# A causal convolution feeding a gated layer: the first tile's seven tap products are turned and summed by TensorE

## The diff under test

Tile 0's six sums on VectorE are left out. Each of its seven products lies in one of four buffers; TensorE transposes every product as soon as it is there, and the seven transposes add up in PSUM: four of 128x128 a product for features 0 to 127, and four for features 64 to 191, of which the upper 64 are used. The product after the fourth waits until TensorE has turned the one four before it. The 14 matmuls that ran during the convolution, with unused results, are left out. The remaining 64 features are split by one instruction each instead of two. Pair 0's x is one strip, in which tile 1 reads its first six positions where tile 0's x lies; tile 1's own part is loaded ahead of w2 and without separate loads of its earlier positions; w2 is loaded and cast in halves, and one split of w1 stands a chunk later.

```diff
-        x_in = [sb(f"x_in{i}", [P, (PAD + TI) * D], F32) for i in range(2)]
+        x_strip = sb("x_in", [P, 2 * (PAD + TI) * D], F32)
+        x_in = [x_strip[:, i * (PAD + TI) * D:(i + 1) * (PAD + TI) * D] for i in range(2)]
...
-        FIRST_X = 16 * (1 + HALO_DMAS)
+        FIRST_X = [16 * (1 + HALO_DMAS), 16]
...
+        def times_tap(eng, dst, first, i, k):
+
+            heads = x_strip[:, first * D:(first + TI) * D].rearrange("p (i h g) -> p i h g", i=TI, h=H)
+            weights = taps[:, TI * i:TI * (i + 1), :, k]
+            return eng.tensor_tensor(dst[:].rearrange("p i (h g) -> p i h g", h=H), heads,
+                                     weights.unsqueeze(3).to_broadcast([P, TI, H, G]), ALU.mult)
+
+        def product(k):
+
+            return [acc, *tap_x][k % 4]
+
+        def conv_instruction(eng, pair, i, n):
 
             what, k, _ = STEPS[n]
             tap = tap_x[k % 3]
             if what == "x":
-                dst = acc if k == 0 else tap
-                heads = x_in[i][:, k * D:(k + TI) * D].rearrange("p (i h g) -> p i h g", i=TI, h=H)
-                weights = taps[:, TI * i:TI * (i + 1), :, k]
-                return eng.tensor_tensor(
-                    dst[:, rows].rearrange("p i (h g) -> p i h g", h=H), heads[:, rows],
-                    weights[:, rows].unsqueeze(3).to_broadcast([P, rows.stop - rows.start, H, G]), ALU.mult)
+                first = TI if static(pair) and (pair, i) == (0, 1) else i * (PAD + TI)
+                return times_tap(eng, acc if k == 0 else tap, first + k, i, k)
             dst, cols = {"+": (acc, slice(0, D)), "main": (attn_main, slice(0, P)),
                          "rem": (attn_rem, slice(P, D))}[what]
-            return eng.tensor_tensor(dst[:, rows], acc[:, rows, cols], tap[:, rows, cols], ALU.add)
+            return eng.tensor_tensor(dst[:], acc[:, :, cols], tap[:, :, cols], ALU.add)
...
-                sp.dma_start(x_in[t][:, (PAD - TI * t) * D:], x_rows[:, 0:(TI * (t + 1)) * D]).then_inc(x_loaded[t], 16)
+                sp.dma_start(x_strip[:, (PAD + TI * t) * D:(PAD + TI * (t + 1)) * D],
+                             x_rows[:, TI * t * D:TI * (t + 1) * D]).then_inc(x_loaded[t], 16)
+
+            def load_w2(half):
+
+                chunks = slice(half * W2_SPLIT, (half + 1) * W2_SPLIT)
+                sp.dma_start(w2_raw[:, chunks], w_out.rearrange("(c p) d -> p c d", p=P)[:, chunks])\
+                    .then_inc(w2_loaded[half], 16)
 
...
             first_x(0)
             sp.wait_ge(halo_zero, 1)
             for b in range(2):
-                halo_of_batch(sp, 0, b)
+                halo_of_batch(sp, b)
             load_w1(0)
             load_w1(1)
-            sp.dma_start(w2_raw[:], w_out.rearrange("(c p) d -> p c d", p=P)).then_inc(w2_loaded, 16)
+            first_x(1)
+            load_w2(0)
             load_w1(2)
-            first_x(1)
-            sp.wait_ge(halo_zero, 2)
-            for b in range(P // PER_BATCH):
-                halo_of_batch(sp, 1, b)
-            halo_of_ends(sp, 1)
             load_w1(3)
+            load_w2(1)
             load_gen(1)
...
-                sp.wait_ge(conv_step, CONV * (2 * pair + i + 1))
-                sp.dma_start(x_in[i][:], x_rows[:, bass.ds((2 * pair + 2 + i) * TI * D - PAD * D, (PAD + TI) * D)])\
+                sp.wait_ge(conv_step, CONV * (2 if static(pair) and pair == 0 else 2 * pair + i + 1))
+                sp.dma_start(x_in[i], x_rows[:, bass.ds((2 * pair + 2 + i) * TI * D - PAD * D, (PAD + TI) * D)])\
...
+                elif static(pair) and (pair, i) == (0, 0):
+                    act.copy(a_rem[0][REM:P], bank[REM:P]).then_inc(a_hi_done, APARTS - 1)
...
+            def w2_parts_hi(half):
+
+                chunks = slice(half * W2_SPLIT, (half + 1) * W2_SPLIT)
+                act.wait_ge(w2_loaded[half], 16)
+                act.copy(w2_parts[:, chunks, 0], w2_raw[:, chunks]).then_inc(w2_hi_done, 1)
+
             act.wait_ge(spark_set, 1)
             act.activation(spark[:], spark[:], ACT.Exp)
             act.wait_ge(halo_zero, 1)
             for b in range(2, P // PER_BATCH):
-                halo_of_batch(act, 0, b)
-            halo_of_ends(act, 0)
+                halo_of_batch(act, b)
+            halo_of_ends(act)
             exp(0)
             w1_parts_hi(0)
             w1_parts_hi(1)
-            act.wait_ge(w2_loaded, 16)
-            act.copy(w2_parts[:, :, 0], w2_raw[:]).then_inc(w2_hi_done, 1)
             for half in range(2):
                 a_parts_hi(0, 0, half)
+            w2_parts_hi(0)
             for s in range(2):
                 sigmoid(s, s)
                 hidden_hi(s, s)
-                w1_parts_hi(2 + s)
+            w1_parts_hi(2)
 
...
-                    if first and k in (3, 5):
-                        w1_parts_hi(4 + (k - 3) // 2)
+                    if first and k in (2, 3, 5):
+                        w1_parts_hi({2: 3, 3: 4, 5: 5}[k])
+                    if first and k == 4:
+                        w2_parts_hi(1)
...
+                    if static(pair) and (pair, i) == (0, 0):
+                        dve.tensor_tensor(a_rem[0][0:REM], bank[REM:P], a_rem[0][REM:P].bitcast(F32),
+                                          ALU.subtract).then_inc(a_lo_done, APARTS - 1)
+                        return
...
+            def first_products():
+
+                dve.wait_ge(x_loaded[0], FIRST_X[0])
+                dve.wait_ge(smax_step, SMAX)
+                for k in range(K):
+                    if k >= 4:
+                        dve.wait_ge(part_turned, k - 3)
+                    times_tap(dve, product(k), k, 0, k).then_inc(conv_step, 1 if k < K - 1 else CONV - K + 1)
+
...
-                dve.wait_ge(w2_hi_done, 1)
+                dve.wait_ge(w2_hi_done, q + 1)
...
-            for n in range(CONV):
-                conv(0, 0, n)
+            first_products()
             w1_parts_lo(0)
             for half in range(2):
                 a_parts_lo(0, 0, half)
             w1_parts_lo(1)
 
-            FIRST_FILL = [("w2", 0, 0), ("w1", 1, 2), ("w1", 3, 3), ("w1", 5, 4), ("w2", 6, 1), ("w1", 8, 5)]
+            FIRST_FILL = [("w2", 0, 0), ("w1", 2, 2), ("w1", 3, 3), ("w1", 5, 4), ("w2", 6, 1), ("w1", 8, 5)]
 
...
-            def warm():
-
-                pe.matmul(y_ps[:, 0], w1_hi[:, 0, 0, 0:P], w1_hi[:, 0, :, 0:2 * P],
-                          start=True, stop=True, skip_group_check=True)
-
-            pe.wait_ge(w1_hi_done, 1)
-            for n in range(CONV - 8, CONV - 1):
-                pe.wait_ge(conv_step, n)
-                for _ in range(2):
-                    warm()
+            def turn_sum():
+
+
+                for k in range(K):
+                    pe.wait_ge(conv_step, k + 1 if k < K - 1 else CONV)
+                    for b in range(TI):
+                        mm = pe.matmul(turn_ps[:, b * P:(b + 1) * P], product(k)[:, b, 0:P], ident[:],
+                                       start=(k == 0 and b == 0), stop=(k == K - 1), is_transpose=True,
+                                       skip_group_check=True)
+                    if k == K - 1:
+                        mm.then_inc(turned, 1)
+                    for b in range(TI):
+                        mm = pe.matmul(up_ps[2][:, b * P:(b + 1) * P], product(k)[:, b, D - P:], ident[:],
+                                       start=(k == 0 and b == 0), stop=(k == K - 1), is_transpose=True,
+                                       skip_group_check=True)
+                    mm.then_inc(turned if k == K - 1 else part_turned, 1)
+
             pe.wait_ge(ident_done, 1)
-            turn(0, 0, 0)
-            turn(0, 0, 1)
+            turn_sum()
             pe.wait_ge(w1_lo_done, 1)
             first_up()
             up(1, 0, 1)
```

More of the change, by code:

```diff
@@ L130, in dynamic_conv_glu_kernel @@
         w1_loaded = [sem(f"w1_loaded{i}") for i in range(len(GROUPS))]
-        w2_loaded = sem("w2_loaded")
+        w2_loaded = [sem(f"w2_loaded{i}") for i in range(2)]
         halo_zero = sem("halo_zero")
@@ L144, in dynamic_conv_glu_kernel @@
         conv_step = sem("conv_step")
+        part_turned = sem("part_turned")
         turned = sem("turned")
@@ L213, in dynamic_conv_glu_kernel @@
         assert len(STEPS) == CONV
-        def conv_instruction(eng, i, n, rows):
+        def times_tap(eng, dst, first, i, k):
[6 more added lines that the diff above has]
+        def conv_instruction(eng, pair, i, n):
             what, k, _ = STEPS[n]
@@ L219, in conv_instruction, with halo_of_batch, halo_of_ends @@
             if what == "x":
-                dst = acc if k == 0 else tap
-                heads = x_in[i][:, k * D:(k + TI) * D].rearrange("p (i h g) -> p i h g", i=TI, h=H)
-                weights = taps[:, TI * i:TI * (i + 1), :, k]
-                return eng.tensor_tensor(
-                    dst[:, rows].rearrange("p i (h g) -> p i h g", h=H), heads[:, rows],
```

(21 more changed lines are left out.)

## The computation

```python
# x (4, 4096, 192), weight_gen (4, 4096, 8, 7)
w = softmax(weight_gen, axis=-1)               # with max subtracted, sum + 1e-9
x_pad = concatenate([zeros(B, 6, 192), x], 1)
x_unf = x_pad[:, s + k, :]                     # (B, S, 7, 8 heads, 24)
a = einsum('bshk,bskhg->bshg', w, x_unf)       # weighted sum of seven shifted x
a = a.reshape(16384, 192)
gate = sigmoid(a @ w_gate)                     # w_gate (192, 1536)
val = a @ w_val                                # w_val  (192, 1536)
out = (gate * val) @ w_out                     # w_out  (1536, 192)
```

## The kernel as it stood

| | before |
|---|---|
| time, median of 3 | 1354.23 us (1353.93 to 1354.64) |
| time of the profiled execution | 1354.12 us |
| span of the profile | 1352.3 us |
| PE busy | 1334.2 us (99%) |
| DVE busy | 1025.3 us (76%) |
| ACT busy | 600.0 us (44%) |
| HBM read, written | 39.43 MB, 12.58 MB |

### One profiled run, no edit

The page is one execution under the profiler, slowest core; times in us unless marked ns, Lnnn a source line. Parts: engine busy times, 40 slices in busy tenths (PEclk is TensorE's granted clock), DMA queues, the critical chain, the costliest instruction groups (busy, mean ns, idle before and its releaser), DMA issues.

```text
span 1352.3 us, 20100 instructions
## 1 busy us (share of the span) xinstructions
PE 1334.2 (99%) x6956; PEld 1163.1 (86%) x6956; DVE 1025.3 (76%) x1481; ACT 600.0 (44%) x959; POOL 0.7 (0%) x6
## 2 busy tenths in 40 slices
PE   5999999999999999999999999999999999999999
PEld 4888888888888888888888888888888888888887
DVE  9887877777877778777788777787777877777744
ACT  4544444444543445444354443544444454343443
POOL 0000000000000000000000000000000000000000
PEclk9999999999999999999999999999999999999999
DMA  7110111201112111121011111111110111101000
GB/s 229 37 41 20 41 37 53 60 21 47 56 41 59 23 47 53 40 59 52 20 54 49 48 52 23 53 47 47 52 54 25 47 56 41 52 22 46 21 13 24
DMA packets 109361, 63.00 MB, mean 47 GB/s; under 512 B 95136, under 2 KB 100124, under 8 KB 109336
## 3 DMA queue, kind: packets, MB, share of 16 engines
q1 hardware_dynamic: 109238, 62.38, 16.2%
q10 hardware_dynamic: 98, 0.30, 0.1%
HBM read 39.43 MB, written 12.58 MB: 38 GB/s over the span
## 4 chain that ended last, share of the span: by engine, by line
PE 96%; DVE 2%; SPq 1%; issue 1%; DMA 0%; ACT 0%; ACTq 0%; DVEq 0%
PE up_ps L772 65%; PE y_ps L802 21%; PE y_ps L805 10%; SPq L303 1%; DVE tap_x L223 0%; DMA x_in<-in_x_dram 0%; DVE acc L228 0%; SPq L309 0%; ACT sig L391 0%; DMA turned_rem<-flip_rem 0%; DVE hid L566 0%; DVE x_in L576 0%; DVE h_lo L570 0%; ACT h_hi L396 0%; PE turn_ps L753 0%
## 5 line engine op out<-in xcount | busy, mean ns | idle before, releaser
L566 DVE TENSOR_TENSOR hid<-up_ps,sig 128x512 f32<-128x512 f32 x384 | 265.6, 692 | 261.1 <-PE up_ps L772 112.6
L802 PE MATMUL y_ps<-w_parts,h_hi 128*128 128x384 f32 x1536 | 456.4, 353 | 0.0
L396 ACT CAST h_hi<-hid 128x512 fp32r<-128x512 f32 x384 | 238.6, 621 | 444.1 <-DVE hid L566 433.2
L805 PE MATMUL y_ps<-w_parts,h_lo 128*128 128x192 f32 x1536 | 385.1, 251 | 0.0
L391 ACT ACTIVATE sig<-up_ps 128x512 f32<-128x512 f32 x384 | 229.7, 598 | 251.2 <-PE up_ps L772 250.7
L772 PE MATMUL up_ps<-a_hi,w_hi 128*128 128x512 f32 x768 | 310.2, 404 | 1.2 <-DVE a_rem L544 0.7
L805 PEld LDWEIGHTS y_ps<-w_parts,h_lo 128*128 128x128 f32 x1536 | 292.1, 190 | 16.4
L772 PE MATMUL up_ps<-a_rem,w_hi 128*128 128x512 f32 x768 | 304.1, 396 | 0.0
L802 PEld LDWEIGHTS y_ps<-w_parts,h_hi 128*128 128x128 f32 x1536 | 288.4, 188 | 17.0 <-DVE h_lo L570 0.2
L772 PE MATMUL up_ps<-a_hi,w_lo 128*128 128x512 f32 x768 | 302.3, 394 | 0.0
L772 PE MATMUL up_ps<-a_lo,w_hi 128*128 128x512 f32 x768 | 301.6, 393 | 0.0
(11 more groups left out here) (48 smaller groups left out, 322.6 us busy)
## 6 DMA issues: line engine op xcount, KB each, us to landing
x_in<-in_x_dram SPq DMA_DIRECT2D x30, 960.0 KB
out_dram<-y SPq DMA_DIRECT2D x31, 384.0 KB, 2.3
turned_main<-flip_main SPq DMA_DIRECT2D x432, 16.0 KB, 1.8
gen<-in_weight_gen_dram SPq DMA_DIRECT2D x16, 224.0 KB, 4.6
turned_rem<-flip_rem SPq DMA_DIRECT2D x216, 16.0 KB, 1.8
w_raw<-in_moe_w_out_dram SPq DMA_DIRECT2D x1, 1152.0 KB, 6.4
w_raw<-in_moe_w_gate_dram SPq DMA_DIRECT2D x6, 128.0 KB, 6.4
w_raw<-in_moe_w_val_dram SPq DMA_DIRECT2D x6, 128.0 KB, 6.7
```

The source lines that it names most:

```text
L396: act.copy(h_hi[k % HB][:], hid[k % 2][:]).then_inc(h_hi_done, 1)
L566: dve.tensor_tensor(hid[k % 2][:], val_ps(k)[:], sig[k % 2][:], ALU.mult).then_inc(hid_done, 1)
L802: pe.matmul(y_ps[:, b, 0:2 * D], h_hi[k % HB][:, cols], w2_parts[:, j].rearrange("p a d -> p (a d)"), start=(j == 0), stop=False, skip_gro ...
L805: mm = pe.matmul(y_ps[:, b, 0:D], h_lo[k % HB][:, cols], w2_parts[:, j, 0], start=False, stop=(j == FC - 1), skip_group_check=True)
```

## Expected

TensorE was taken to set the end (96% of the chain), so only an earlier start counts: turn 2.4 us earlier plus split 0.2, sum 2.6 to 5, likeliest near 3, giving 1351.1 us, range 1348.9 to 1356.2.

## Timing with the edit

The edit hardly moved the run time (-0.22%).

| | before | change |
|---|---|---|
| time, median of 14 runs | 1354.15 us (1353.74 to 1354.64) | 1351.17 us (1350.25 to 1352.50) |
| time of the profiled execution | 1354.12 us | 1351.07 us |
| span of the profile | 1352.3 us | 1349.3 us |

The ratio is 0.9978, with a 95% interval of 0.9971 to 0.9985: 2.98 us less. The 14 runs of the change lie 2.25 us apart, those of before 0.90 us.

What follows compares the result with a forecast made beforehand.

Steps and rivals of the forecast that it cites:

- Seven products alone end near 13.85 us: Tile 0's start on VectorE: without the sums, seven products at about 0.87 us each end near 13.85 us.
- Eight transposes take about 0.92 us, twice that at the slow clock: TensorE's added 56 transposes: eight a product take about 0.92 us, or 1.8 us at half clock rate.
- The slow clock lasts five us from TensorE's first work, until 13.7 us: TensorE's start: about 2.7 products are turned at half rate by 13.7 us, the other 4.3 end near 17.7.
- Transposes don't raise the clock at all, the strongest way to end slower: 56 transposes last about 12 us to 20.6, up products run slow too: 1356.7 us; slower by over 0.2% had 0.19.
- The turn is done 2.4 us earlier, and the single split saves 0.2: Tile 0's transposes on TensorE finish some 2.4 us earlier than before; splitting the remainder once saves 0.2 us.
- the forecast of 2.6: Low end of the summed gain at the kernel's start, between 2.6 and 5 us.
- the likeliest gain: Of the summed gain between 2.6 and 5 us, the value near 3 us was called likeliest.
- The loads keep up: Loads at the start are expected to keep up, as tile 1's second x copy and earlier positions are gone.
- All of the gain lies in the first 22 us: Only an earlier start of TensorE's up products counts, so the whole gain comes in the kernel's first 22 us.

## Review

### Why the prediction was right

The forecast was 1351.1 us, the measurement 1351.17. The main cause stood in it: TensorE sums the seven products while it turns them, so tile 0's sums leave VectorE, and TensorE's stream of up products, which sets the end, starts earlier. Its first product with the remaining features (128 to 191) came at 18.68 us instead of 22.04 in the first trace and at 19.55 in a second. With tile 0's sums put back on VectorE and the loads and casts of weights left as changed, the time was 1353.93 us, that is, the time before (1354.07 on that chip). With the new turn alone and the old loads and casts it was 1354.90. So neither part does it by itself.

- **Seven products alone end near 13.85 us.** They ended at 14.48 us, since VectorE waited twice for a buffer that TensorE hadn't turned yet (0.35 and 0.16 us). With TensorE busy from 1.5 us on the waits were gone and the products ended near 14.0. The end of the convolution before, 18.96 us, was that of the first 128 features only; the remaining 64 were summed at 19.30 us.
- **Eight transposes take about 0.92 us, twice that at the slow clock.** It was 0.87 us, and 1.71 to 1.73 at the slow clock. Start to start, a transpose took 0.109 us and 0.21 us. The page's granted clock reads 1.00 all through this stretch: the trace's record of the clock begins only with the rise, and the page counts the time ahead of it as full speed. After a gap of 2.82 us in the kernel with the new turn and the old loads and casts the record says 0.50, which is 1.2 GHz.
- **The slow clock lasts five us from TensorE's first work, until 13.7 us.** The five us were read a little short from the trace of before: its slow matmuls lasted from 13.16 to 18.85 us, 5.7 us. In the change the clock rose at 12.60 us in one trace and 14.20 in another; three variants with the same transposes had 12.27, 14.13 and 14.27. So a single moment was forecast for something that moves by two us. Between the two traces of the change 1.60 us more at the slow clock made the up products 0.87 us later, and that is most likely the source of the changed kernel's wider spread (2.25 us over 14 runs). What the slow clock costs was isolated: with 19 unused matmuls ahead of the first product the kernel took 1349.12 us, 2.05 less than the change, with five runs only 0.38 us apart. By the Trainium skill, page "TensorE: Matmul & The Clock Gate", Part 1, the throttled state is the default, activity releases it, and the transition point varies between runs of one kernel; the traces agree, with 12.60 and 14.20 us.
- **Transposes don't raise the clock at all, the strongest way to end slower.** It didn't happen. From 8.7 us on TensorE did nothing but transposes, and their spacing halved at 12.60 us. The price was a little low by its own figures, too: 56 transposes at 1.84 us for eight last 12.9 us, to 21.6, and not 12 to 20.6 us. Part 4 of the same page of the Trainium skill says that the fast clock doesn't engage for transposes since they don't count as busy in the same way. The trace of float32 transposes here differs, from 0.21 to 0.109 us, and decides.
- **The turn is done 2.4 us earlier, and the single split saves 0.2.** By the prediction's own figures it is less: 19.74 us before, less 17.7, is 2.0, or 2.25 from the end of the whole turn before at 19.95 us. It ended at 16.91 us in the first trace, 3.0 us earlier, and at 17.76 in the second, 2.2 us. The product with the remaining features was 3.36 us earlier in the first and 2.49 in the second; the forecast of 2.6 lay between them. That the likeliest gain was then put near 3 had no term of its own.
- **The loads keep up.** No wait of TensorE for a load appeared. But the step left out ScalarE's casts of those loads. Two of them stand ahead of sigmoids that TensorE now needs sooner, and the 0.57 us of lead lost between 18.7 and 28.3 us is there: with both moved behind their sigmoids that stretch took 8.91 us instead of 9.61 (9.60 in the second trace), and the time was 1350.74 us, 0.43 under the change's, which the intervals don't tell from nothing. The old arrangement would have cost all: with w2 whole and cast ahead of tile 0, ScalarE held the first up product to 19.59 us and TensorE lost its clock in the gap. With the same cast behind tile 0's, but still whole, the first sigmoid was late and the kernel took 1353.48 us.
- **All of the gain lies in the first 22 us.** This failed, though the sum hid it. The kernel before loses time near 1221 us, because one transfer of a shuffle is issued 2.84 us late. With the changed loads that late issue doesn't occur, also where tile 0's sums stay on VectorE, and the last matmul is 3.96 us earlier than before although the lead had been 2.83 at 1200 us. The end of the kernel takes about that much back: from the last matmul to the end it takes 4.50 us in the changed kernel and 3.54 before. Without these two terms the prediction would have been nearly as near, but the agreement to 0.1 us is partly luck.

What stays open: the late issue is there in the three traces with the loads of before (7.94, 8.00 and 7.80 us for eight transfers) and in none of the five with the changed loads (5.10 or 5.11 us). In each of the three, and in none of the five, an 8 KB packet of the instruction queue q14 runs between the eight issues (at 1215.78, 1216.10 and 1214.82 us). That SyncE waits there for its own program, whose length the loads changed, is the likely reading; no run tested it. The longer end, 4.06 to 4.50 us in all six traces with the new turn and 3.54 and 3.62 us in the two without it, wasn't tried either. In the change's trace 97% of the last store's bytes are through 2.76 us after the last matmul (before: 2.63), but the final packets follow one by one, at 8 to 23 GB/s after a burst of 350, until 3.53 us (before: 2.72).

### What to carry to other kernels

Where one engine makes parts and sums them before a transpose on TensorE, the sum can be had from PSUM, if TensorE would idle meanwhile; price it at the clock that TensorE has at that moment, and look whether something can wake it earlier (here worth 2 us). When a first stage is shortened, go through every queue that it used to hide: here a cast of 2.1 us in ScalarE's order, harmless before, was enough to take the whole gain. And compare two traces at the same work in several places, not only at the end: the same net change can hold a term of one microsecond in each direction.

### What the runs showed of the hardware that was not expected

- 2.82 us without work let TensorE's granted clock fall to 0.50, and the next up products, 512 columns each, ran 0.43 us apart instead of 0.23 for the first six of them.
- The page's granted clock showed 1.00 from the first microsecond while transposes took twice their later time. The trace's record of the clock begins at the rise (12.60 us in the change, 18.85 us before), and durations on either side of it agree: ahead of the first entry the page's 1.00 is no evidence.
- The rise came between 3.5 and 5.6 us after the first transpose in five traces with the same transposes (12.27 us from 8.77, 14.13 from 8.56), and with one and the same program at 12.60 and at 14.20 us.
- One issue on SyncE's queue started 3.48 us after its neighbour instead of 0.64, late in the kernel, with a packet of the instruction queue inside the gap, and it was absent in every trace with the changed loads of the very start.
